# Where one expert's output is weighed, and leaf inverses as two half blocks joined by TensorE

**Profile.** How to read it: one execution, slowest core, us unless ns; L and a number is a source line. 1 busy time by engine, 2 the same in 40 slices (tenths; PEclk the granted TensorE clock), 3 DMA queues, 4 the chain that set the end, 5 groups by cost and what they waited for, 6 DMA issues and landing times.

```text
span 2134.1 us, 41882 instructions
## 1 busy us (share of the span) xinstructions
PE 2065.1 (97%) x15381; PEld 1697.0 (80%) x15381; DVE 1540.1 (72%) x2277; ACT 1079.2 (51%) x1879; POOL 930.5 (44%) x829
## 2 busy tenths in 40 slices
PE   8789999998999999999999999999999999999999
PEld 7677778876788888778888888888888888888887
DVE  8888825676666777886666678766666778777777
ACT  4655543243444444645444446445444557666665
POOL 1000010477888977874554558654554630000000
PEclk7899999999999999999999999999999999999999
DMA  5434434433333233352222234422222220000001
GB/s 145 115 90 106 117 95 165 158 118 97 115 105 108 86 118 130 123 191 86 65 86 74 88 95 146 141 77 85 65 86 74 64 89 15 16 15 15 0 15 74
DMA packets 92350, 194.93 MB, mean 91 GB/s; under 512 B 9152, under 2 KB 52992, under 8 KB 86848
## 3 DMA queue, kind: packets, MB, share of 16 engines
q1 hardware_dynamic: 92224, 193.18, 28.8%
HBM read 146.65 MB, written 41.78 MB: 88 GB/s over the span
## 4 chain that ended last, share of the span: by engine, by line
PE 54%; POOL 3%; DVE 2%; issue 1%; ACT 0%; DVEq 0%; ACTq 0%
PE h L1185 3%; PE h L1187 3%; PE h L1186 3%; PE p_h L1185 3%; PE p_h L1186 3%; PE p_h L1187 3%; PE cy_y_y L1160 2%; PE cy_y_y L1156 2%; PE cy_y_y L1157 2%; PE am_y L1156 2%; PE am_y L1157 2%; PE am_y L1160 2%; PE p_h L1048 2%; PE p_h L1050 2%; PE p_h L1049 2%; PE h L1050 1%
## 5 line engine op out<-in xcount | busy, mean ns | idle before, releaser
L1839 POOL TENSOR_TENSOR ulo<-uraw,uhi 128x512 fp32r<-128x512 f32 x210 | 318.5, 1549 | 236.2 <-ACT uhi L1603 175.7
L1844 POOL TENSOR_TENSOR dlo<-draw,dhi 128x512 fp32r<-128x512 f32 x126 | 164.0, 1331 | 174.7 <-ACT dhi L1608 174.7
L2397 DVE SCALAR_TENSOR_TENSOR hlo<-sums,hhi 128x512 fp32r<-128x512 f32 x168 | 177.4, 1056 | 63.7 <-ACT hhi L1667 61.5
L1815 POOL TENSOR_TENSOR wlo<-stage,whi (+1 forms) x30 | 39.0, 1310 | 367.9 <-ACT whi L1437 367.9
L2397 DVE SCALAR_TENSOR_TENSOR hlo<-kept,hhi 128x512 fp32r<-128x512 f32 x168 | 186.1, 1127 | 0.5
L1850 POOL TENSOR_TENSOR acc<-acc,py 128x512 f32<-128x512 f32 x126 | 182.1, 1473 | 2.4 <-DVE py L2406 2.4
L1667 ACT ACTIVATE hhi<-kept 128x512 fp32r<-128x512 f32 x168 | 100.6, 629 | 162.9 <-DVE kept L2425 119.7
L1667 ACT ACTIVATE hhi<-sums 128x512 fp32r<-128x512 f32 x168 | 105.6, 629 | 114.7 <-DVE sums L2425 94.8
L1185 PE MATMUL h<-xhi,uhi 128*128 128x512 f32 x357 | 140.7, 394 | 10.2 <-DVE sums L2425 6.8
L1185 PE MATMUL p_h<-xhi,uhi 128*128 128x512 f32 x357 | 140.5, 394 | 2.1 <-DVE sums L2425 1.2
L1186 PE MATMUL h<-xlo,uhi 128*128 128x512 f32 x357 | 139.7, 391 | 0.0
(11 more groups left out here) (380 smaller groups left out, 5794.2 us busy)
## 6 DMA issues: line engine op xcount, KB each, us to landing
uraw<-w_scratch SPq DMA_DIRECT2D x28, 1280.0 KB, 5.6
draw<-wcat SPq DMA_DIRECT2D x42, 768.0 KB, 4.4
w_scratch<-uraw SPq DMA_DIRECT2D x14, 1280.0 KB, 5.4
pb<-p_scratch SPq DMA_DIRECT2D x48, 256.0 KB, 4.8
kq<-kqt SPq DMA_DIRECT2D x48, 192.0 KB, 3.6
stage<-wcat SPq DMA_DIRECT2D x10, 768.0 KB, 4.8
uraw<-wcat SPq DMA_DIRECT2D x28, 256.0 KB, 3.3
a_scratch<-acc SPq DMA_DIRECT2D x8, 768.0 KB, 4.7
```

Source lines behind the costliest of these rows:

```text
L1839: pool.tensor_tensor(ulo[buf][:, c], uraw[buf][:, c], uhi[buf][:, c].bitcast(F32), ALU.subtract).then_inc(mo["up_lo"], 1)
L1844: pool.tensor_tensor(dlo[buf][:, c], draw[buf][:, c], dhi[buf][:, c].bitcast(F32), ALU.subtract).then_inc(mo["down_lo"], 1)
L2397: dve.scalar_tensor_tensor(out=hlo[:, c % CH, :], in0=cell_sum[c], scalar=0.0, in1=hhi[:, c % CH, :].bitcast(F32), op0=ALU.max, op1=ALU.su ...
```

**Timings so far.**

| | before |
|---|---|
| time, median of 3 | 2136.48 us |
| the profiled execution, its own time | 2135.84 us |
| its span in the trace | 2134.1 us |
| TensorE busy | 2065.1 us, 97% |
| VectorE busy | 1540.1 us, 72% |
| ScalarE busy | 1079.2 us, 51% |
| GpSimd busy | 930.5 us, 44% |
| mean granted clock of TensorE | 0.983 |

**Task.**

```python
def _attn_ref(q, k, v, beta):                      # B, H, S, D = 4, 8, 768, 48
    k_n = k / (np.linalg.norm(k, axis=-1, keepdims=True) + 1e-06)
    for t in range(S):
        kt, vt, bt = (k_n[:, :, t], v[:, :, t], beta[:, :, t, None])
        y[:, :, t] = np.einsum('bhd,bhde->bhe', q[:, :, t], state)
        v_old = np.einsum('bhde,bhd->bhe', state, kt)
        state = state + bt[:, :, :, None] * np.einsum('bhd,bhe->bhde', kt, vt - v_old)

def _moe_ref(x, w_gate, w1, w2):                   # N, D, E, F = 3072, 384, 8, 1024
    P = ...                                        # exp of the logits, balanced 8 times
    for e in range(E):
        h = np.maximum(x @ w1[e], 0.0)
        out += P[:, e:e + 1] * (h @ w2[e])

def _moe2_ref(x, w_in, w_out):                     # 384 -> 2048 -> 384
    h = x @ w_in
    return ((h * np.cos(h)) @ w_out).astype(np.float32)
```

**Modification.** Of the weighing and the forms: pair 0's `weigh_first` for tile 1 moves into the opening unit, ahead of its low parts of weights, and that for tile 0 ahead of the next unit's low parts. In the unit before a switch of pairs ScalarE copies parts 7, 8 and 9 and makes one ReLU first, then splits two forms, and the other four later; VectorE takes its three low parts of forms later. Of the leaves of groups 2 to 5: VectorE eliminates the two 16x16 diagonal blocks of a leaf at once (`half_columns`), TensorE makes the block below them in two runs of 128 small matmuls (`joins_of`, `turned_of`) with a copy by ScalarE between them (`joined_of`), and VectorE subtracts the result in `z_x` and transposes it again (`fixed_of`). Group 1 stays as it was.

```diff
-COLS = {0: (10, 21), 1: (21, L - 1), 3: (1, 10)}
+COLS = {0: (9, HL - 1), 3: (1, 9)}
...
+        def joins_of(g):
+            pe.wait_ge(a["zt_half"], g)
+            pe.wait_ge(a["m_evac"], 4 * g)
+            for n in range(U):
+                for q in range(4):
+                    r, f = slice(L * q, L * q + L), L * (q % 2)
+                    mm = pe.matmul(am_ps[0][r, n * HL:(n + 1) * HL], keyed(g, n // RU)[r, n % RU, f:f + L], z_t[r, n, 0:HL],
+                                   start=True, stop=True)
+            mm.then_inc(a["join_made"], 1)
+
+        def turned_of(g):
+            pe.wait_ge(a["join_evac"], STEPS + g - 1)
+            pe.wait_ge(a["pool_zeroed"], 3 + g - 1)
+            for n in range(U):
+                for q in range(4):
+                    r = slice(L * q, L * q + L)
+                    mm = pe.matmul(am_ps[1][r, n * HL:(n + 1) * HL], Y1[r, n, :], z_x[r, n, HL:L], start=True, stop=True)
+            mm.then_inc(a["turned_done"], 1)
...
                 unread(UNREAD[g, c], am_ps[1 if (g, c) == (0, 3) else 0])
+            if g >= 1 and c == 2 and g + 1 < NG:
+                joins_of(g + 1)
...
         def beside_update(g, c):
+            if g >= 1 and c == 2 and g + 1 < NG:
+                turned_of(g + 1)
...
+        def joined_of(g):
+            act.wait_ge(a["join_made"], STEPS + g - 1)
+            act.activation(Y1[:, :, 0:HL], am_ps[0][:, :].rearrange("p (n i) -> p n i", i=HL), ACT.Copy,
+                           scale=lower_all[:, 0:1]).then_inc(a["join_evac"], 1)
...
+                if g >= 1 and c == 2 and near:
+                    joined_of(g + 1)
                 updates(g, c)
...
-            if before_switch:
-                act.wait_ge(mo["x_chain"], FORM_SUMS * (i + 2))
-                act.wait_ge(mo["x_beside"], 2 * (i + 1))
-                for k in range(SPARE):
-                    split_form(i + 1, k)
...
             relu_of(u, x, half, 0, 4, opening)
             keep(u, 9, t32, banks[1])
+            if before_switch:
+                act.wait_ge(mo["x_chain"], FORM_SUMS * (i + 2))
+                act.wait_ge(mo["x_beside"], 2 * (i + 1))
+                for k in range(2):
+                    split_form(i + 1, k)
             relu_of(u, x, half, 3, 6, opening)
             relu_of(u, x, half, 1, 7, opening)
...
+            if before_switch:
+                for k in range(2, SPARE):
+                    split_form(i + 1, k)
             act.wait_ge(mo["cell_lo"], CELLS * u + 2)
...
+        def rest_zeroed(g):
+            pool.wait_ge(a["m_done"], 4 * g)
+            pool.memset(Y1[:, :, HL:L], 0.0).then_inc(a["pool_zeroed"], 1)
+
         for g in range(NG):
             leaf_mask(g)
+            if g >= 2:
+                rest_zeroed(g)
...
             if half == 0 and not opening:
                 add_y(x - 1, 1)
+            if opening:
+                weigh_first(0, 1)
+            if first and i == 0:
+                weigh_first(0, 0)
             if not ending:
                 for chunk in range(UP_CHUNKS):
                     up_lo(u + 1, 1 - half, chunk, saved)
...
-            if first:
+            if first and i > 0:
                 weigh_first(i, 1)
                 weigh_first(i, 0)
...
+        def half_start(g):
+            dve.wait_ge(a["leaf_masked"], g + 1)
+            if g == 2:
+                dve.memset(t_leaf[:, HL:L, 0:HL], 0.0)
+            leaf_link(dve.tensor_tensor(t_half, a_half, bpn.rearrange("p (a j) -> p a j", j=HL).unsqueeze(2).broadcast_to([P, 2, HL, HL]),
+                                        ALU.mult))
+
+        def half_columns(lo, hi):
+            for j in range(lo, hi):
+                r = HL - 1 - j
+                t = t_half[:, :, j + 1:HL, 0:j]
+                x = prod[:, 0:2 * r * j].rearrange("p (a i c) -> p a i c", a=2, c=j)
+                leaf_link(dve.tensor_tensor(x, t_half[:, :, j + 1:HL, j:j + 1].broadcast_to([P, 2, r, j]),
+                                            t_half[:, :, j, 0:j].unsqueeze(2).broadcast_to([P, 2, r, j]), ALU.mult))
+                leaf_link(dve.tensor_tensor(t, t, x, ALU.add))
...
+        def fixed_of(g):
+            dve.wait_ge(a["turned_done"], STEPS + g - 1)
+            dve.wait_ge(a["zx_first"], g)
+            z = z_x[:, :, HL:L]
+            dve.tensor_tensor(z, z, am_ps[1][:, :].rearrange("p (n i) -> p n i", i=HL), ALU.subtract).then_inc(a["z_done"], 1)
+            dve.wait_ge(a["z_done"], g)
+            dve.transpose(z_t[:, :, :], z_x[:, :, :]).then_inc(a["zt_done"], 1)
...
-                    if near:
-                        leaf_end(g + 1)
+                    if near and g == 0:
+                        leaf_end(1)
+                    elif near:
+                        fixed_of(g + 1)
...
-                        leaf_init(g + 2)
+                        half_start(g + 2)
...
-                if near and c < 2:
-                    leaf(*(COLS if g else FIRST_COLS)[c])
+                if g == 0 and c < 2:
+                    leaf(*FIRST_COLS[c])
+                elif near and c == 0:
+                    half_columns(*COLS[0])
+                elif near and c == 1:
+                    half_end(g + 1)
...
-            if before_switch:
-                for k in range(3):
-                    low_of_form(i + 1, k)
...
             low_of(u, 3)
+            if before_switch:
+                for k in (X0, X1, X2):
+                    low_of_form(i + 1, k)
             read(15)
```

More of the change, by code:

```diff
@@ L183, in build @@
     ident8 = place("ident8", [P, N_EXP])
+    lower_all = place("lower_all", [P, 1])
     assert at[0] <= nc.sbuf_usable_end
@@ L1461, in _ @@
             act.activation(lower_of[r, q % 2:q % 2 + 1], lower[r, 1, 0:1], ACT.Copy).then_inc(a["lower_split"], 1)
+        act.activation(lower_all[:, :], lower[:, 1, 0:1], ACT.Copy).then_inc(a["lower_split"], 1)
         first_extract(0)
@@ L1473, in _ @@
         extract(1, 3, 4)
-        act.wait_ge(a["lower_split"], 4)
+        act.wait_ge(a["lower_split"], 5)
         act.wait_ge(a["pool_zeroed"], 2)
@@ L2083, in half_blocks, with half_end @@
             dve.transpose(z_x[:, :, :].rearrange("p n i -> p i n"), t_leaf[:, :, :]).then_inc(a["zx_first"], 1)
+        def half_start(g):
[12 more added lines that the diff above has]
+                leaf_link(dve.tensor_tensor(t, t, x, ALU.add))
+        def half_end(g):
+            leaf_link(dve.tensor_tensor(t_half, t_half, bp.rearrange("p (a i) -> p a i", i=HL).unsqueeze(3).broadcast_to([P, 2, HL, HL]),
+                                        ALU.mult))
+            leaf_link(dve.tensor_copy(t_leaf[:, :, :].rearrange("p i j -> p (i j)")[:, 0:L * L:L + 1], bp[:, :]))
+            dve.wait_ge(a["m_done"], 4 * g)
+            dve.wait_ge(a["sc_done"], 8 * g)
+            z_of, t_of = z_t.rearrange("p n j -> p j n"), t_leaf[:, :, :].rearrange("p i j -> p j i")
+            dve.transpose(z_of[:, 0:HL, :], t_of[:, 0:HL, :]).then_inc(a["zt_half"], 1)
+            dve.transpose(z_x[:, :, :].rearrange("p n i -> p i n"), t_leaf[:, :, :]).then_inc(a["zx_first"], 1)
+        def fixed_of(g):
[5 more added lines that the diff above has]
+            dve.transpose(z_t[:, :, :], z_x[:, :, :]).then_inc(a["zt_done"], 1)
         def fixed(c):
@@ L2211, in _ @@
                 if far and c == 3:
-                    leaf(*COLS[c])
+                    half_columns(*COLS[c])
                 if g == 1 and c == 1:
```

**Outcome.** The edit cost 2.5% of the run time.

The kernel became slower: 2189.8 us (median of 4 runs, 2187.26 to 2191.13) against 2136.97 us (median of 4), a ratio of 1.0246 with a 95% interval of 1.0234 to 1.0258. The forecast was 2123 us. The profiled execution took 2191.13 us, its span is 2189.4 us.

The account below looks back on a forecast made before the run. Outside the attention stage TensorE was taken as the bound, losing time only in waits and the clock falls after them. From 2136.5 us, minus 11 (weighing), minus 3.5 (form splits), plus 1 (leaves) gave 2123 us, range 2113 to 2132 us.

Parts of the forecast that it names:

- weighing expert 0's output earlier: Expert 0, 500 to 540 us: moving GpSimd's six products ahead of weight splits removes TensorE's wait and clock dip; 11 us won.
- the order of the form splits: Before the first pair switch, 860 to 870 us: two kept copies go before the splits; 3.5 of 4 us won.
- the leaves: Attention stage, four groups: shorter VectorE inverses win about 7 us, TensorE's added small matmuls cost 9; called plus 1 us.
- the discount of 2 us: Expert 0's weighing: 11 us credited of 13, since the same queue still starts TensorE's neighbours late here and there.
- TensorE pays 2.3 us a group for the joins, 9 us in all: Leaves, four groups: 256 more small matmuls per group at about 9 ns each at full clock, unless they fill idle time.
- VectorE's shorter leaves win about 7 us: Leaves: VectorE loses some 50 us, but TensorE waited only 5.0 us for its residual; with clock dips about 7 us.
- The slower way that was named: Joins, ScalarE's copy and correction delay each merge 4 us; earlier weighing holds back weight splits: 2150 us; chance of slower 0.03.

**Why the prediction was wrong.**

The forecast was 2123 us, from three terms: 11 us won by weighing expert 0's output earlier, 3.5 us won by the order of the form splits, 1 us lost by the leaves. Measured were 14 us won, 12.7 to 14.5 us lost and 52.4 to 55.5 us lost; the lower and upper figures differ because the kernel before itself moved by up to 3 us between the sessions in which these kernels ran.

The main cause of the measured outcome is TensorE's supply of instructions. The new leaves give it 2048 more matmuls of 32x32 by 32x16, in eight runs of 256, each with a weight load of its own. Instructions reach TensorE in loads of 16,384 bytes, at best one per 3.45 us in this trace; one holds 128 such matmuls with their weight loads, and these execute in 1.3 us at the full clock and 1.9 us at the half. So TensorE empties its stock in the middle of a run and stands still, 13 times, 24 us in all; each stall ended 1.2 to 1.8 us after a load had landed. Another 26.7 us are the matmuls' own execution. The granted clock of the stage fell from 0.92 to 0.84 in the mean, to 0.50 right behind the first stalls, and unchanged large matmuls rose from 427 to 479 ns. Two runs show that it is the matmuls and not the new chain between the engines: the kernel before with 2048 such matmuls that nobody reads, and nothing else but a wait that keeps them in order, took 2190.15 us against 2133.87 us, the same loss, with its stalls at the same matmuls; the changed kernel with a quarter of them and every wait, copy and correction in place took 2136.92 us. And 64 large matmuls in the same places, with no stall at them, cost 12.9 us for 17.2 us of busy time, where the small ones cost 56 us for 25.4.

Point by point:

- *The weighing waits behind weight splits and holds up the next spread of probabilities, VectorE and TensorE; 11 us to win.* Right in mechanism and nearly in size. With it alone the kernel took 2121.66 us against 2135.71 us. The missing matmuls had said 13 us, and the discount of 2 us was not needed; 1.7 us of the 14 came at the first switch of pairs, which the forecast had not counted here.
- *ScalarE's form splits ahead of a switch of pairs (of token tiles) cost 4 us, at the first switch alone; 3.5 us to win.* Wrong in sign. The hole was real, and putting three kept copies before the splits took that wait of 2.1 us away. The step that failed was to count only the wait that is removed: VectorE's three low parts of forms were moved too, to a place directly ahead of a sum that TensorE waits for, where GpSimd splits forms at the same time and each takes 1.7 us, against 0.68 us where GpSimd was idle. TensorE then waited 4.8 us for that sum at both switches, with its clock down behind it. Weighing and form splits together took 2134.33 us, 12.7 us more than the weighing alone. That VectorE's new order makes the hole is read from the timelines; neither VectorE's nor ScalarE's new order was run alone.
- *TensorE pays 2.3 us a group for the joins, 9 us in all.* This is the step that decided. The price of one, 9 ns at the full clock, was right: 128 in a row started 8.5 ns apart there. The term built on it was wrong in two ways. The code's 128 calls per run are 256 matmuls in the trace, so there are 2048 and not 1024 of them; with the half clock in part of the runs their execution is 26.7 us and not 9. And the waits for instructions were put at nothing: the price was read from group 0, where joins came in runs of 64 with other work between, and a run of 256 in one piece also waits for its instructions. The price is a step and no slope: the whole new leaf chain with 512 matmuls in runs of 64 cost about 3 us over the old leaves, the other 1536 cost 50 to 53 us.
- *VectorE's shorter leaves win about 7 us, since TensorE waits less for VectorE's residual.* The wait for the residual did fall, from 5.0 to 0.2 us, but no time came of it. With 8 calls per group in place of 256, so with the leaves nearly free for TensorE, the kernel took 2138.57 us against 2135.71 us. TensorE waited 7.5 us for ScalarE's copy between the two runs instead. That this wait is what used up the gain is likely and not shown; no run took the copy out.
- *The slower way that was named,* a chain of 4 us per group and weight splits held back by the weighing, would have ended at 2150 us. Neither part happened in the changed kernel: its trace has no wait of TensorE for that copy, and the weighing won. The sign that this way named came true, and for another reason.

The sign of the trouble was in the profile of before: 16.7 us of TensorE's idle time there, summed over its groups, are "issue", nearly all in the attention stage and at small matmuls. Group 0's joins themselves have 0.6 us of it. The forecast gave it no term.

**What to carry to other kernels.**

A small matmul costs TensorE two instructions, a weight load and a matmul, as well as its execution, and a call of the fp32 ones here made four (128 calls, 256 pairs): before work is moved to it in hundreds of small pieces, count the instructions in the trace of a like group, and look at what "issue" idle time the stage already has. Pieces of some 64 between large matmuls were absorbed here; runs of 256 were not. When a change moves several things, price each move's new place as well as its old one; here the part that gained 14 us was hidden behind two that lost 67 together.

**What the runs showed of the hardware that was not expected.**

TensorE's instructions came in loads of 16,384 bytes (256 instructions). In the attention stage of all eight traces two loads were never less than 3.3 us apart, also where hardly another transfer ran, and work resumed 1.2 to 1.8 us after a load had landed. A run of small matmuls on 32x32 tiles uses a load up twice as fast: 128 in 1.3 us at the full clock, 8.5 ns apart, and 1.9 us at the half. Large matmuls did not have this trouble: 64 more of 128x128 by 128x512 cost 12.9 us for 17.2 us of busy time, while 2048 small ones cost 56 us for 25.4 us. VectorE's subtraction of 128x512 from SBUF took 0.68 us while GpSimd was idle and 1.7 us beside GpSimd's of the same kind. What keeps two loads 3.4 us apart is open; no run here touched it.
